# Attention contexts computed with the values as stationary weights, and the softmax division moved ahead of the transposition

### What is the reference?

```python
# per chunk of 32 tokens, for 4 batches, 8 heads of 64 features, 768 tokens a batch
k_full = concat([mem_k, k[chunk_start - 16 : chunk_end + 8]])      # at most 8 + 56 keys
v_full = concat([mem_v, v[the same range]])
scores = (q_c @ k_full.T) / sqrt(64)
a = exp(scores - max(scores)); a = a / (sum(a) + 1e-9)
out[chunk] = a @ v_full
# the heads side by side: x is 3072 x 512
h = x @ w_in;  r = max(h, 0);  x = (s * r * r + b) @ w_out          # 512 -> 2048 -> 512
h = x @ w_in2; x = (h - tanh(h)) @ w_out2                           # 512 -> 2048 -> 512
```

### What was edited?

The contexts swap their operands. Before, the transposed probabilities (64 keys x 32 tokens) are the weights and the values (64 keys x 64 features) move, with tokens on the output's partitions; after, the values are the weights and the probabilities move, with features on the output's partitions. The four matmuls of one chunk position then lie on the four quarters (64 x 64) of the array. Both forms have 64 matmuls a quad. The second transposition, the scaled tile `mixed` and its semaphores are gone; the copy into `x_raw` reads the contexts themselves. The division is done on the probabilities, 128 x 512 values, before they are transposed. The quads take other units, so that quads 0 and 1 fill the first half of `x_raw`. Steps of the attention and the order for tile 0 are changed as the diff shows; the rows of the first `w_in` are put in another order on the host, to fit the order of the features.

```diff
 P_SLOTS = 2
 QKV_SLOTS = 9
 S_STEPS = {6 * v: v for v in range(QUADS)}
-T_STEPS = {6 * v + 2: v for v in range(QUADS)}
-C_STEPS = {6 * v + 3: v for v in range(QUADS)}
-X_STEPS = {6 * v + 4: v for v in range(QUADS)}
+N_STEPS = {6 * v + 1: v for v in range(QUADS)}
+T_STEPS = {6 * v + 3: v for v in range(QUADS)}
+C_STEPS = {6 * v + 4: v for v in range(QUADS)}
+QUAD_UNITS = [[(0, 0), (0, 1), (1, 0), (1, 1)], [(0, 2), (1, 2), (2, 2), (3, 2)], [(2, 0), (2, 1), (3, 0), (3, 1)]]
 W_FIRST = 3
 W_LAST = [2 * M - 2, 2 * M - 1]
 W_POOL = 2 * M - DOWN_LAG - 1
...
 
         def context_at(A, v):
-            return attention_banks(A, v)[:, :, 0:QUAD * HDIM].rearrange("p h (u d) -> p h u d", u=QUAD)
+            return attention_banks(A, v)[:, :, 0:2 * P].rearrange("p h (s q) -> p h s q", s=2)
+
+        def context_home(v):
+
+            if v == 1:
+                return x_raw[:, :, 2 * P:3 * P].rearrange("p (s h) q -> p h s q", h=2)
+            return x_raw[:, v:v + 2, 0:2 * P].rearrange("p h (s q) -> p h s q", s=2)
 
...
             def quad_transpose(A, v):
-                pe.wait_ge(probs_exp, QUADS * A + v + 1)
+                pe.wait_ge(probs_scaled, QUADS * A + v + 1)
                 for i in range(QUAD):
                     mm = pe.transpose(turned_at(A, v)[:, i // 2, i % 2],
                                       probs[:, v % P_SLOTS, i].rearrange("p h k -> p (h k)"), ident[:])
@@ -271,22 +275,18 @@
             def quad_context(A, v):
                 pe.wait_ge(probsT_copied, QUADS * A + v + 1)
                 at = context_at(A, v)
-                for i in range(QUAD):
-                    _, _, val = unit_parts(A, QUAD * v + i)
+                for n in range(2):
+                    units = (2 * n, 2 * n + 1) if v == 1 else (n, n + 2)
                     for c in range(CHUNKS):
-                        for hd in range(2):
-                            rows = slice(hd * HDIM, (hd + 1) * HDIM)
-                            toks = slice(c * CHUNK, (c + 1) * CHUNK)
-                            mm = pe.matmul(at[toks, hd, i], probsT[rows, i, toks], val[rows, c],
-                                           start=True, stop=True)
+                        for odd, i in enumerate(units):
+                            _, _, val = unit_parts(A, QUAD * v + i)
+                            for hd in range(2):
+                                keys = slice(hd * HDIM, (hd + 1) * HDIM)
+                                rows = slice((hd ^ odd) * HDIM, ((hd ^ odd) + 1) * HDIM)
+                                toks = slice(c * CHUNK, (c + 1) * CHUNK)
+                                mm = pe.matmul(at[rows, hd, n, toks], val[keys, c], probsT[keys, i, toks],
+                                               start=True, stop=True)
                 mm.then_inc(context_ready, 1)
-
-            def quad_turn(A, v):
-                pe.wait_ge(context_scaled, QUADS * A + v + 1)
-                for i in range(QUAD):
-                    mm = pe.transpose(turned_at(A, v)[:, i // 2, i % 2],
-                                      mixed[:, i].rearrange("p h d -> p (h d)"), ident[:])
-                mm.then_inc(context_turned, 1)
...
@@ -341,8 +341,6 @@
                         quad_transpose(T + 1, T_STEPS[s])
                     if attend and s in C_STEPS:
                         quad_context(T + 1, C_STEPS[s])
-                    if attend and s in X_STEPS:
-                        quad_turn(T + 1, X_STEPS[s])
                     if s >= DOWN_LAG:
                         down(T, T0, s - DOWN_LAG)
 
@@ -353,20 +351,17 @@
                     up_slice(m, k, k)
 
             quad_scores(0, 0)
+            quad_scores(0, 1)
             pe.wait_ge(ident_loaded, 16)
             quad_transpose(0, 0)
-            quad_scores(0, 1)
             quad_context(0, 0)
-            quad_turn(0, 0)
+            quad_scores(0, 2)
             quad_transpose(0, 1)
-            quad_scores(0, 2)
             quad_context(0, 1)
+            quad_transpose(0, 2)
+            quad_context(0, 2)
             up_first(0)
-            quad_turn(0, 1)
-            quad_transpose(0, 2)
             up_first(1)
-            quad_context(0, 2)
-            quad_turn(0, 2)
             up_first(2)
             up_first(3)
             tile(0, 0, True)
...
 
             def quad_copy(A, v, T=None):
-                act.wait_ge(context_turned, QUADS * A + v + 1)
+                act.wait_ge(context_ready, QUADS * A + v + 1)
                 if v == 0 and T is not None:
                     act.wait_ge(x_lo_ready, KD * (T + 1))
-                dst = x_flat[:, v * QUAD * P:(v + 1) * QUAD * P].rearrange("p (b c) -> p b c", b=2)
-                nc.scalar.activation(dst, attention_banks(A, v)[:, :, 2 * P:4 * P], ACT.Copy).then_inc(context_copied, 1)
+                nc.scalar.activation(context_home(v), context_at(A, v), ACT.Copy).then_inc(context_copied, 1)
 
             def split_x_slice(k):
                 nc.scalar.activation(x_hi[:, k], x_raw[:, k], ACT.Copy).then_inc(x_hi_ready, 1)
...
@@ -487,17 +481,17 @@
                     load_w(n + 1)
 
             def split_x_first(k):
-                act.wait_ge(context_copied, -(-(k + 1) * G // QUAD))
+                act.wait_ge(context_copied, 2 if k < 2 else 3)
                 split_x_slice(k)
 
             quad_exp(0, 0)
             split_w_first(0)
             quad_exp(0, 1)
             quad_copy(0, 0)
-            split_x_first(0)
+            quad_exp(0, 2)
             split_w_first(1)
             quad_copy(0, 1)
-            quad_exp(0, 2)
+            split_x_first(0)
             split_x_first(1)
             quad_copy(0, 2)
             split_x_first(2)
...
                     .then_inc(w_lo_ready, 1)
 
+            def edges(A, v):
+                return [i for i in range(QUAD) if QUAD_UNITS[v][i][1] == (0, G - 1)[A % 2]]
+
             def quad_peak(A, v):
                 dve.wait_ge(scores_ready, QUADS * A + v + 1)
                 sc = scores_at(A, v)
                 side = (0, G - 1)[A % 2]
-                edges = [i for i in range(QUAD) if (QUAD * v + i) % G == side]
-                for i in edges:
+                for i in edges(A, v):
                     at = sc[0:CHUNK, :, i, MEM:MEM + LEFT] if side == 0 else sc[P - CHUNK:P, :, i, KEYS - RIGHT:KEYS]
-                    ins = nc.vector.tensor_scalar(at, at, MASKED, None, ALU.add)
-                ins.then_inc(scores_masked, 1)
-                dve.wait_ge(scores_masked, QUADS * A + v + 1)
+                    nc.vector.tensor_scalar(at, at, MASKED, None, ALU.add).then_inc(scores_masked, 1)
+                if edges(A, v):
+                    dve.wait_ge(scores_masked, QUAD * A + sum(len(edges(A, n)) for n in range(v + 1)))
                 nc.vector.tensor_reduce(peak[:, v], sc, mybir.AxisListType.X, ALU.max).then_inc(peak_found, 1)
                 dve.wait_ge(peak_found, QUADS * A + v + 1)
...
                                         peak[:, v].unsqueeze(3).to_broadcast([P, 2, QUAD, KEYS]), ALU.subtract)\
                     .then_inc(scores_shifted, 1)
 
-            def quad_invert(A, v):
+            def quad_norm(A, v):
                 dve.wait_ge(probs_exp, QUADS * A + v + 1)
                 nc.vector.tensor_reduce(den[:, v], probs[:, v % P_SLOTS].rearrange("p u h k -> p h u k"),
                                         mybir.AxisListType.X, ALU.add).then_inc(den_summed, 1)
@@ -561,20 +557,16 @@
                 nc.vector.tensor_scalar(den_eps[:, v], den[:, v], EPS, None, ALU.add).then_inc(den_added, 1)
                 dve.wait_ge(den_added, QUADS * A + v + 1)
                 nc.vector.reciprocal(rden[:, v], den_eps[:, v]).then_inc(den_inverted, 1)
+                dve.wait_ge(den_inverted, QUADS * A + v + 1)
+                p = probs[:, v % P_SLOTS].rearrange("p u h k -> p h u k")
+                nc.vector.tensor_tensor(p, p, rden[:, v].unsqueeze(3).to_broadcast([P, 2, QUAD, KEYS]), ALU.mult)\
+                    .then_inc(probs_scaled, 1)
 
             def quad_turned_copy(A, v):
                 dve.wait_ge(probsT_ready, QUADS * A + v + 1)
                 wait(dve, context_ready, QUADS * A + v)
                 nc.vector.tensor_copy(probsT[:].rearrange("p (b u) q -> p b u q", b=2), turned_at(A, v))\
                     .then_inc(probsT_copied, 1)
-
-            def quad_scale(A, v):
-                dve.wait_ge(den_inverted, QUADS * A + v + 1)
-                dve.wait_ge(context_ready, QUADS * A + v + 1)
-                wait(dve, context_turned, QUADS * A + v)
-                nc.vector.tensor_tensor(mixed[:].rearrange("p u h d -> p h u d"), context_at(A, v),
-                                        rden[:, v].unsqueeze(3).to_broadcast([P, 2, QUAD, HDIM]), ALU.mult)\
-                    .then_inc(context_scaled, 1)
 
             def split_x_slice(T, k, i):
...
                         value(T, T0, s)
                     if attend and s in S_STEPS:
                         quad_peak(T + 1, S_STEPS[s])
```

(43 more changed lines are left out.)

### What did one profiled run look like?

The page is one execution under the profiler, slowest core; times in us unless marked ns, Lnnn a source line. Parts: engine busy times, 40 slices in busy tenths (PEclk is TensorE's granted clock), DMA queues, the critical chain, the costliest instruction groups (busy, mean ns, idle before and its releaser), DMA issues.

```text
span 1170.7 us, 20706 instructions
## 1 busy us (share of the span) xinstructions
PE 1145.7 (98%) x9024; PEld 1075.6 (92%) x9024; DVE 471.5 (40%) x836; ACT 370.3 (32%) x682; POOL 7.5 (1%) x7
## 2 busy tenths in 40 slices
PE   4899999999999999999999999999999999999998
PEld 3799999999999999999999999999999989999997
DVE  4566435344453443544456233232323233232322
ACT  2354323233232232332445222232323222232322
POOL 0000000000000000000002000000000000000000
PEclk8799999999999999999999999999999999999999
DMA  7342112112121131210433001010101001010000
GB/s 282 110 171 94 69 46 85 61 62 76 47 73 46 46 118 47 73 46 1 145 126 127 1 9 46 1 55 1 54 1 54 1 1 55 1 54 1 28 1 27
DMA packets 24345, 68.50 MB, mean 59 GB/s; under 512 B 2624, under 2 KB 2752, under 8 KB 24256
## 3 DMA queue, kind: packets, MB, share of 16 engines
q1 hardware_dynamic: 19648, 51.39, 12.6%
q10 hardware_dynamic: 4608, 15.80, 3.9%
HBM read 54.59 MB, written 12.58 MB: 57 GB/s over the span
## 4 chain that ended last, share of the span: by engine, by line
PE 96%; DVE 0%; ACT 0%; issue 0%; ACTq 0%
PE h_ps L295 15%; PE h_ps L297 15%; PE h_ps L296 15%; PE acc_ps L318 8%; PE acc_ps L327 8%; PE acc_ps L328 8%; PE acc_ps L319 8%; PE acc_ps L320 8%; PE acc_ps L326 7%; PE att_ps L260 1%; PE att_ps L280 1%; PE att_ps L287 1%; PE att_ps L267 1%; DVE w_lo L535 0%; ACT w_hi L407 0%
## 5 line engine op out<-in xcount | busy, mean ns | idle before, releaser
L295 PE MATMUL h_ps<-x_hi,w_hi 128*128 128x384 f32 x1024 | 346.3, 338 | 8.4 <-DVE x_lo L581 5.4
L297 PE MATMUL h_ps<-x_hi,w_lo 128*128 128x384 f32 x1024 | 345.1, 337 | 0.0
L296 PE MATMUL h_ps<-x_lo,w_hi 128*128 128x384 f32 x1024 | 344.3, 336 | 0.0
L436 ACT ACTIVATE act_tmp<-h_ps 128x384 f32<-128x384 f32 x256 | 125.7, 491 | 526.2 <-PE h_ps L297 526.2
L295 PEld LDWEIGHTS h_ps<-x_hi,w_hi 128*128 128x128 f32 x1024 | 193.3, 189 | 15.7 <-DVE x_lo L581 6.4
L296 PEld LDWEIGHTS h_ps<-x_lo,w_hi 128*128 128x128 f32 x1024 | 193.4, 189 | 4.8
L297 PEld LDWEIGHTS h_ps<-x_hi,w_lo 128*128 128x128 f32 x1024 | 193.2, 189 | 0.0
L592 DVE TENSOR_TENSOR act_tmp<-h_ps,act_tmp 128x384 f32<-128x384 f32 x128 | 71.4, 558 | 273.2 <-ACT act_tmp L436 273.2
L318 PE MATMUL acc_ps<-g_hi,w_hi 128*128 128x384 f32 x512 | 178.6, 349 | 0.0
L320 PE MATMUL acc_ps<-g_hi,w_lo 128*128 128x384 f32 x512 | 171.2, 334 | 0.0
L319 PE MATMUL acc_ps<-g_lo,w_hi 128*128 128x384 f32 x512 | 171.2, 334 | 0.0
(11 more groups left out here) (61 smaller groups left out, 647.1 us busy)
## 6 DMA issues: line engine op xcount, KB each, us to landing
qkv_sb<-qkv_in SPq DMA_DIRECT2D x93, 320.0 KB, 4.2
w_raw<-w_in ACTq DMA_DIRECT2D x28, 512.0 KB, 3.2
x_scratch<-y SPq DMA_DIRECT2D x8, 768.0 KB, 3.5
x_raw<-x_scratch SPq DMA_DIRECT2D x8, 768.0 KB, 6.1
out<-y SPq DMA_DIRECT2D x7, 768.0 KB, 4.2
w_raw<-w_in SPq DMA_DIRECT2D x2, 512.0 KB, 6.7
qkv_sb<-w_in ACTq DMA_DIRECT2D x2, 512.0 KB, 7.0
out<-y SPq DMA_DIRECT2D x3, 256.0 KB, 2.0
```

Of the source, the lines that this page charges most:

```text
L295: pe.matmul(h, wh, x_hi[:, k], start=(i == 0), stop=False, skip_group_check=True)
L296: pe.matmul(h, wh, x_lo[:, k], start=False, stop=False, skip_group_check=True)
L297: mm = pe.matmul(h, wl, x_hi[:, k], start=False, stop=(i == KD - 1), skip_group_check=True)
L436: nc.scalar.activation(act_tmp[:, m % 2], h_ps[:, m % 2, 0:TILE], ACT.Tanh if second(T0) else ACT.Relu).then_inc(act_done, 1)
```

### How fast was the old version?

| | before |
|---|---|
| time, median of 3 (lowest to highest) | 1173.5 us (1173.22 to 1174.03) |
| the profiled execution: its own time, span | 1172.55 us, 1170.7 us |
| granted clock of TensorE, mean | 0.991 of full speed |
| busy: PE, PEld, DVE, ACT | 1145.7, 1075.6, 471.5, 370.3 us |
| chain that ended last: share of PE | 96% |

### What was expected?

TensorE was taken to bound the steady part, hiding DVE and ACT there. Terms of -9.0 us (second transposition), +2 us (contexts) and -3 us (tile 0's start) summed to -10 us, giving 1163.5 us, range 1157 to 1171.

### What happened to the run time?

The kernel now needs 0.85% less time.

| | before | after |
|---|---|---|
| time, median of 6 (lowest to highest) | 1173.24 us (1172.96 to 1174.03) | 1163.69 us (1162.03 to 1163.99) |
| ratio, 95% interval | | 0.9915 [0.9902, 0.9928] |
| profiled execution: own time, span | 1172.55 us, 1170.7 us | 1163.88 us, 1162.1 us |
| granted clock, mean | 0.991 | 0.998 |

What follows compares the result with a forecast made beforehand.

Steps and rivals of the forecast that it cites:

- the lost second transposition: Under the steps of seven tiles, three quads each: removing four transposes a quad saves 0.43 us each, 9.0 us in all.
- dearer contexts: 64 context matmuls a quad in the new form cost 0 to 0.2 us more, likeliest 0.1 us, 2 us in all.
- an earlier start of tile 0: Ahead of tile 0's steps, the last quad's second transposition and its waits go: about 3 us saved, perhaps less.
- Perhaps less, since the first steps also wait for weights: Reservation on tile 0's early gain of about 3 us: waits of the first steps for weights may shrink it.
- The forecast's way to a slower kernel: Weight loads of 64 columns bind: contexts take twice 0.79 us, 16.6 us added against 12 saved, 1178 us; slower by over 0.2%: 0.09.
- The multiplications and copies that moved on VectorE and ScalarE: In the steady part, whatever DVE and ACT lose or gain is hidden behind TensorE, which is busy throughout.

### Why the sum was right and two of its terms were not

The prediction was 1163.5 us and the measured median 1163.69. It added three terms (a "quad" is a third of a tile's attention, the "turn" its second transposition): the lost second transposition -9.0 us, dearer contexts +2 us, an earlier start of tile 0 -3 us. By the runs they are -9.4, +6.3 and about -5.7 us, which gives -8.8 us against 8.7 in the profiled executions. That the total came out was luck: two terms were wrong by 4.3 and 2.7 us, with opposite signs.

**The main cause of the gain is the order in which tile 0's attention is prepared.** The forecast put this order at nothing. With it alone, in the kernel before, the median fell from 1172.94 to 1166.98 us; in its profiled execution, the slowest of four, the steps were 4.2 us earlier throughout. With the old order put back into the changed kernel the time was 1170.65 us: 7 of the 9.6 us were gone. Before, TensorE had part of tile 0's first up steps ahead of quad 2's contexts. Their input was there at 28.85 us, but TensorE waited until 30.37 us for a split of x, worked six matmuls of the steps, and started the contexts at 32.59 us. With the attention of all quads first they start at 28.37 us, and the up slices fill TensorE's later waits for quad 2 instead. Quad 2's exponentials were held too (input there at 22.4 us, run at 26.34; with the order alone at 21.84), but of that only 0.5 us was left when VectorE came to copy the transposed probabilities.

The forecast gave the early gain to the lost turn and its waits: 3 us, from quad 2's last pieces before (the turn of 1.11 us and waits of 0.84 and 1.83 us). That holds only behind the new order. With the new form and the old order the sixth ReLU of tile 0 (the sixth up step's) came 0.8 us later than before. Behind the new order the form does bring quad 2's last copy from 31.54 to 28.70 us, 2.8 us, of which 1.2 lie between its contexts and its copy and the rest ahead of them. At the sixth ReLU 1.5 us of this were left (5.7 against 4.2 us), and kernels with the same preparation of tile 0 differ there by up to 0.9 us. "Perhaps less, since the first steps also wait for weights" did happen: at the second ReLU the changed kernel was 8.1 us ahead of the one before, and then it waited 2.24 us for the split of a weight slice (1.12 us before), after which its matmuls ran at the lower clock for 3.4 us, and 5.7 us were left. Some 0.6 us of the longer wait is VectorE's moved work: the sums and the division for tile 1's first quad (38.13 to 39.97 us) now stand ahead of that split, which started 3.34 us behind the second ReLU instead of 2.76.

**The turn** was sized rightly: 0.43 us a quad from the chain, and 0.447 us by the pace of the kernel that has old contexts and no turn. With TensorE busy throughout and no wait in that part, the 21 turns under the steps are worth 9.4 us.

**The contexts** are where the prediction's reading of the rows failed. It took the 12 ns a matmul of the old form (0.79 us / 64) for a price per instruction that the new form would pay too, and allowed 0.1 us a quad for the wider loads. Measured: 0.30 us a quad, 6.3 us in all. Nor is 12 ns a fixed price: 64 matmuls with 32 columns loaded and 32 moving took 0.69 us, 11 ns each. The bound changes with the form. The new form loads 64 columns instead of 32 into each place of the array (the part of it that the weights of one matmul take) and has four places instead of eight, so each place is loaded twice as often with twice the columns. With 32 columns loaded in the same four places the contexts took 0.69 us instead of 1.06; with 64 instead of 32 moving columns 1.09 us; with two places instead of four 1.99 us. So each place takes 62 to 66 ns for a load of 64 columns with its matmul, whether 32 or 64 columns move, and that binds now. (In the run with two places, matmuls of one place also wrote the same part of PSUM in pairs, which no run separates.) The Trainium skill, "TensorE: Matmul & The Clock Gate", section "LDWEIGHTS (loading the stationary operand)", has a load's time as its columns divided by 1.2 in ns, whatever its rows: an estimate of 53 ns for 64 columns. The 62 ns of the run with two places come near it, from above.

The forecast's way to a slower kernel, a context at twice its 0.79 us by the wider loads, named the right mechanism but too large a size. It doubled the 0.79 us of the old form. But with 32 columns loaded twice as often into each place as in the old form the contexts took only 0.69 us, so that loads had not bound the 0.79, and the new form costs 1.06 us and not 1.58. Had the order stayed the old one, the price of the form would have left little: 1170.65 us, 0.15% below before.

The multiplications and copies that moved on VectorE and ScalarE cost nothing under the steps of the steady part, as forecast: in no kernel here does TensorE wait from 60 us on.

### What carries over to other kernels?

When one part of a change shortens a chain and another reorders the queues, price the order apart: look in the trace for instructions whose input was ready while their engine waited for, or worked on, something ahead of them in its queue, and check at the next step how much of that delay is still there. Swapping weights and moving operand of small matmuls keeps the number of instructions and the product of columns, but not the bound: work out for each form how often each place of the array is loaded and with how many columns, beside the time per instruction. Here the layout that came for free saved 0.45 us of transpositions for 0.30 us of loads; loading the 32-column side as weights was the cheaper form by itself.

### What did the runs show of the hardware?

- Places of the array that share its rows load side by side: halving the places from four to two, with the same loads from the same rows, took the 64 matmuls from 1.06 to 1.99 us. That the pairs of writes to the same part of PSUM add to the 1.99 us is not excluded.
- Twice the moving columns (32 to 64) under loads of 64 columns cost 0.03 us in 64 matmuls.
- Behind a wait of TensorE of 2.24 us, 41.7 us into the changed kernel, the granted clock was half (1.2 GHz) for 3.4 us. In the kernel with the new order and the old contexts the wait at that place was 1.1 us, and the matmuls behind it kept their 0.17 us (full clock, 2.4 GHz). But in the one with the new form and the old order it was 2.25 us, and the matmuls behind it kept 0.17 us too: a wait of this length is not enough. What else it takes is open. The one execution of six in which the changed kernel's mean granted clock was 1.000 took 1162.03 us; the others, at 0.998, took 1162.84 to 1163.99.
- A window of the profile of the changed kernel showed a granted clock of 1.00 from 25 to 31 us while, from 29.04 to 31.28 us, matmuls of 384 columns started 0.32 us apart; in the kernel before, the matching spacing stands beside a granted clock of 0.50.
